# Fused attention, gated value layer and expert layer: x of a pair transposed one pair later, and weight transfers held back until the first value product

### What does this kernel compute?

```python
# attention: 4 batches x 8 heads, 576 positions, head size 64, 128 features
proj = x @ w_phi                                   # for q and for k
proj = proj - max(abs(proj), axis=-1)
phi = concat(exp(proj), exp(-proj))
kv, z = k_phi^T @ v, sum(k_phi over positions)
x = (q_phi @ kv) / (q_phi . z + 1e-6)              # -> x: 4 x 576 x 512
# gated value layer
gate = sigmoid(sum over k of conv_w[k] * x[s + k - 4])   # 5 taps, causal, per channel
y = (gate * (x @ w_val)) @ w_out
# expert layer: 8 experts, 512 -> 1024 -> 512; the expert of a row is the arg max
# of its logits, or that of the row before it where the local gate holds
out = p[e] * (relu(y @ w1[e]) @ w2[e])
```

### What does the change do?

`xo` gets a second buffer. The transposition of x of pair n moves from the step of pair n+1 to that of pair n+2; that of pair 14 is done ahead of the value stage as a turn of its own, and that of pair 15 stays behind the second value product. The count that the convolution of a pair waits for moves with it. SyncE's queue now waits for the first value product (`val_ok`), where it waited for `wog_made`, before it loads w_out and the first four weight chunks and writes the blank rows. The convolution stays on POOL whole.

```diff
--- before.py
+++ after.py
@@ -104,7 +104,7 @@
     a0 = base + SLOT
     kq_t = place("kq_t", [P, 2, 2, S], F32, a0)
     v_sb = place("v_sb", [P, 2, VW], F32, spot["kq_t"])
-    xo = place("xo", [P, (FULL + 1) * P], F32, spot["v_sb"])
+    xo = place("xo", [P, 2, (FULL + 1) * P], F32, spot["v_sb"])
     kvz = place("kvz", [P, 2, 2, KVW], F32, spot["xo"])
     wogt = place("wogt", [P, P], F32, spot["kvz"])
     q_phi = place("q_phi", [P, 2, G, P], F32, spot["wogt"])
@@ -302,11 +302,11 @@
         few_o_ok = sem("few_o_ok")
         few_out = sem("few_out")
 
-        ALL_TURNS = TURNS * PAIRS + 1
+        ALL_TURNS = TURNS * PAIRS + 2
 
         def x_turned(n):
 
-            return TURNS * n + 4 if n + 1 < PAIRS else ALL_TURNS
+            return TURNS * (n + 3) if n + 2 < PAIRS else TURNS * PAIRS + n + 3 - PAIRS
 
         CONSTS = 23
         PADT = 3
@@ -474,7 +474,7 @@
                 load_v(Step(0, n), n % 2, True)
                 if n == LATE_WVAL:
                     sp.dma_start(wval_sb[:], w_val.rearrange("(c p) n -> p c n", p=P)).then_inc(wval_in, 16)
-            sp.wait_ge(wog_made, 1)
+            sp.wait_ge(val_ok, 1)
             sp.dma_start(wout_sb[:], w_out.rearrange("(c p) n -> p c n", p=P)).then_inc(wout_in, 16)
             for i in range(STAGES):
                 load_chunk(i)
@@ -530,7 +530,7 @@
                                     pattern=[[-1, P]], channel_multiplier=1))
             for h in range(2):
                 rows = slice(h * HALF, (h + 1) * HALF)
-                chain(nc.gpsimd.memset(xo[rows, FULL * P + (1 - h) * HALF:FULL * P + (2 - h) * HALF], 0.0))
+                chain(nc.gpsimd.memset(xo[rows, :, FULL * P + (1 - h) * HALF:FULL * P + (2 - h) * HALF], 0.0))
             chain(nc.gpsimd.memset(padrow[:, 0:C], 0.0))
             chain(nc.gpsimd.memset(padrow[:, C + 1:ROW], 0.0))
             chain(nc.gpsimd.iota(padrow[:, C:C + 1].bitcast(I32), pattern=[[0, 1]], base=TOK,
@@ -647,7 +647,7 @@
 
                 pe.wait_ge(normed, n.times(1, 1))
                 for s in range(FULL + 1):
-                    ins = turn_halves(xo[:, s * P:(s + 1) * P], s * HALF)
+                    ins = turn_halves(xo[:, n.k % 2, s * P:(s + 1) * P], s * HALF)
                 return ins
 
             def turn_mixed(n):
@@ -740,8 +740,8 @@
                 if left >= 1:
                     project_q(n + 1)
                 banks_free(n, 1)
-                if not first:
-                    turn_x(n + (-1))
+                if n.k >= 2:
+                    turn_x(n + (-2))
                 turn_mixed(n).then_inc(turned, 1)
                 if left >= 2:
                     project_mixed(n + 2)
@@ -794,6 +794,8 @@
                                   [xs[b % 2][:, j, c, h * SH:(h + 1) * SH] for j in range(2)], c == 0, c == CT - 1)
                 ins.then_inc(val_ok, 1)
 
+            banks_free(Step(0, PAIRS), 0)
+            turn_x(Step(0, PAIRS - 2)).then_inc(turned, 1)
             pe.wait_ge(wv_lo, CT)
             pe.wait_ge(shifted_ok, PROJ * PAIRS)
             for b in range(B):
@@ -801,7 +803,7 @@
                 for i in range(2 * CT):
                     val(b, i)
                     if b == 0 and i == 1:
-                        banks_free(Step(0, PAIRS), 0)
+                        banks_free(Step(0, PAIRS), 1)
                         turn_x(Step(0, PAIRS - 1)).then_inc(turned, 1)
             pe.wait_ge(gated_ok, B * 2 * CT)
 
@@ -1045,9 +1047,9 @@
                     act.wait_ge(wog_made, 1)
                     nc.scalar.copy(wogt[:], num_ps[:, 0, 0:P]).then_inc(wog_ok, 1)
                 act.wait_ge(turned, n.times(TURNS, 2))
-                if not first:
-                    read_x(n + (-1))
-                    read_x_mixed(n + (-1))
+                if n.k >= 2:
+                    read_x(n + (-2))
+                    read_x_mixed(n + (-2))
                 exp_q_mixed(n).then_inc(turn_read, 1)
                 if first:
                     act.wait_ge(wog_made, 2)
@@ -1077,6 +1079,9 @@
                 g = gate[:, :, b * S:(b + 1) * S]
                 nc.scalar.activation(g, g, ACT.Sigmoid).then_inc(sig_ok, 1)
 
+            act.wait_ge(turned, ALL_TURNS - 1)
+            read_x(Step(0, PAIRS - 2))
+            read_x_mixed(Step(0, PAIRS - 2)).then_inc(turn_read, 1)
             sigmoid(0)
             act.wait_ge(turned, ALL_TURNS)
             read_x(Step(0, PAIRS - 1))
@@ -1223,11 +1228,11 @@
                 nc.vector.reciprocal(rden[:], rden[:]).then_inc(den_ok, 1)
                 dve.wait_ge(den_ok, n.times(3, 3))
                 for h in range(2):
-                    nc.vector.tensor_tensor(xo[:, 0:FULL * P].rearrange("p (s h d) -> p h s d", h=2, d=D)[:, h], full[:, h, :, 0:D],
+                    nc.vector.tensor_tensor(xo[:, n.k % 2, 0:FULL * P].rearrange("p (s h d) -> p h s d", h=2, d=D)[:, h], full[:, h, :, 0:D],
                                             rden[:, h * FULL:(h + 1) * FULL].unsqueeze(2).to_broadcast([P, FULL, D]), ALU.mult)
                 for h in range(2):
                     rows = slice(h * HALF, (h + 1) * HALF)
-                    ins = nc.vector.tensor_scalar(xo[rows, FULL * P + h * HALF:FULL * P + (h + 1) * HALF], mixed[rows, 0:D],
+                    ins = nc.vector.tensor_scalar(xo[rows, n.k % 2, FULL * P + h * HALF:FULL * P + (h + 1) * HALF], mixed[rows, 0:D],
                                                   rden[rows, MIX:G], None, ALU.mult)
                 ins.then_inc(normed, 1)
```

### What did one profiled run look like?

How to read it: one execution, slowest core, us unless ns; L and a number is a source line. 1 busy time by engine, 2 the same in 40 slices (tenths; PEclk the granted TensorE clock), 3 DMA queues, 4 the chain that set the end, 5 groups by cost and what they waited for, 6 DMA issues and landing times.

```text
span 519.6 us, 13578 instructions
## 1 busy us (share of the span) xinstructions
PE 497.4 (96%) x5610; PEld 425.2 (82%) x5610; DVE 304.3 (59%) x492; ACT 261.9 (50%) x450; POOL 222.2 (43%) x224
## 2 busy tenths in 40 slices
PE   6999999999979999999999999999999999999993
PEld 6889898989879997678888788888887777888872
DVE  4788888899866664386506568222465669322231
ACT  2666666767676313554626575222545758322320
POOL 3079999999999980437620001100010002100001
PEclk9999999999999999999999999999999999999998
DMA  8242544242994000007569499111471886111101
GB/s 280 79 146 75 161 139 145 74 143 77 325 372 165 1 0 2 1 0 244 223 244 343 141 352 340 41 40 48 130 288 38 349 307 245 42 49 50 42 21 45
DMA packets 31360, 75.48 MB, mean 145 GB/s; under 512 B 4159, under 2 KB 4415, under 8 KB 31296
## 3 DMA queue, kind: packets, MB, share of 16 engines
q1 hardware_dynamic: 25600, 60.37, 34.2%
q0 software_dynamic: 3104, 9.46, 4.7%
q10 hardware_dynamic: 2592, 4.74, 3.1%
HBM read 57.46 MB, written 17.55 MB: 144 GB/s over the span
## 4 chain that ended last, share of the span: by engine, by line
PE 63%; POOL 31%; DVE 2%; issue 1%; ACT 1%; POOLq 0%; DVEq 0%
POOL gate L572 18%; POOL tap L568 10%; PE turn L659 10%; PE turn L660 10%; PE turn L661 10%; PE num_ps L659 7%; PE num_ps L661 6%; PE num_ps L660 6%; PE pair_ps L878 3%; POOL gate L568 3%; PE turn L871 2%; PE kv_ps L923 1%; PE kv_ps L902 1%; PE kv_ps L769 1%; DVE shifted L1212 1%
## 5 line engine op out<-in xcount | busy, mean ns | idle before, releaser
L572 POOL TENSOR_TENSOR gate<-gate,tap 128x576 f32<-128x576 f32 x64 | 92.9, 1452 | 5.3
L616 POOL DMA_INDIRECT out_rows<-o_sb,meta_cur x18 | 18.7, 1039 | 143.7 <-DVE o_sb L1441 143.7
L1426 DVE TENSOR_TENSOR h_t<-pair_ps,h_t 128x512 fp32r<-128x512 f32 x36 | 24.9, 692 | 92.0 <-ACT h_t L1167 91.9
L659 PE MATMUL turn<-wts,h_t 128*128 128x512 f32 x144 | 60.2, 418 | 0.0
L659 PE MATMUL num_ps<-wts,y_t 128*128 128x512 f32 x144 | 59.6, 414 | 0.1
L660 PE MATMUL turn<-wts,h_t 128*128 128x512 f32 x144 | 57.0, 396 | 0.0
L1160 ACT ACTIVATE h_sb<-num_ps 128x512 f32<-128x512 f32 x36 | 21.6, 599 | 70.3 <-PE num_ps L661 70.3
L660 PE MATMUL num_ps<-wts,y_t 128*128 128x512 f32 x144 | 57.0, 396 | 0.0
L661 PE MATMUL turn<-wts,h_t 128*128 128x512 f32 x144 | 56.9, 395 | 0.0
L661 PE MATMUL num_ps<-wts,y_t 128*128 128x512 f32 x144 | 56.9, 395 | 0.0
L568 POOL TENSOR_SCALAR tap<-x_t,conv_sb 128x576 f32<-128x576 f32 x64 | 54.8, 856 | 0.0
(11 more groups left out here) (209 smaller groups left out, 1108.3 us busy)
## 6 DMA issues: line engine op xcount, KB each, us to landing
ring<-in_w SPq DMA_DIRECT2D x36, 512.0 KB, 6.8
stage<-in_w SPq DMA_DIRECT2D x28, 512.0 KB, 7.1
kq_t<-in_kq SPq DMA_DIRECT2D x15, 576.0 KB, 4.5
sorted_rows<-padrow SPq DMA_DIRECT2D x9, 771.0 KB, 13.9
v_sb<-in_v_aug SPq DMA_DIRECT2D x16, 325.0 KB, 2.9
ysl<-sorted_rows ACTq DMA_DIRECT2D x18, 257.0 KB, 2.7
wout_t<-in_w_out_t SPq DMA_DIRECT2D x1, 1024.0 KB, 8.7
wval_sb<-in_w_val SPq DMA_DIRECT2D x1, 1024.0 KB, 8.0
```

What stands on the lines that cost most here:

```text
L572: nc.gpsimd.tensor_tensor(g, g, tap[:, t % 2, :], ALU.add).then_inc(conv_step, 1)
L659: nc.tensor.matmul(dst, x[0], w[0], start=first, stop=False)
L1426: V.tensor_tensor(parts[1], proj_ps[half][:], parts[0].bitcast(F32), ALU.subtract).then_inc(ht_ok, 1)
```

### How long did it take before?

| | |
|---|---|
| measured time | 521.81 us, median of 3 runs (521.01 to 522.91) |
| profiled execution | 521.37 us, span 519.6 us, granted TensorE clock 0.995 |
| PE busy | 497.4 us (96%) |
| PE weight load busy | 425.2 us (82%) |
| DVE busy | 304.3 us (59%) |
| ACT busy | 261.9 us (50%) |
| POOL busy | 222.2 us (43%) |
| chain that ended last | PE 63%, POOL 31%, DVE 2% |

### What happened to the run time?

Change in run time: +1.7%.

The changed kernel takes 530.63 us, median of 4 runs (529.96 to 531.86); the kernel before took 522.36 us in the same comparison (521.01 to 522.96, 4 runs). The ratio is 1.017, with a 95% interval of 1.0141 to 1.0199: 8.3 us slower.

The account below looks back on a forecast made before the run. The prediction took POOL's convolution to bound the kernel up to the logits: 521.8 us plus 8.4 for its later start gives 530.2, plus 0.5 for a slower TensorE, 530.7 us, with a range of 528.0 to 534.5.

Parts of the forecast that it names:

- POOL bounds, not TensorE: Up to the logits: POOL's convolution, 16 pairs at 10.3 us each against 8.7 us per attention pair, sets the time.
- The start moves by 8.4 us, and POOL takes as long as before: POOL's convolution: x of pair 0 comes one 8.7 us step later, some 8.4 us net; the end moves to near 201.7 us.
- the wait of 0.3 us: Attention steps: TensorE's wait for x, 3.3 us in 11 steps, 0.3 us each, is taken away by the change.
- A faster attention only lengthens TensorE's wait: Value stage: time gained in the attention only lengthens the wait for the last sigmoid; TensorE had just 0.74 us idle there.
- 0.5 us for TensorE coming back slower: Last six value products: TensorE, idle some ten microseconds ahead of them, may come back slower; 0.5 us added.
- The other side: fewer collisions on POOL make up for the late start: POOL's taps: collisions with VectorE and DMA fall away, giving about 521 us; chances 0.03 faster, 0.04 within 0.3%.

### Why was the prediction right?

The main cause: POOL's convolution is the longest chain up to the logits, it never pauses, and the change lets it start one attention step later. In the profiles it starts 7.6 us and ends 7.0 us later (200.0 against 193.0 us), and then the tail from the last sigmoid to the logits is 2.4 us longer (15.4 against 13.0), because TensorE, idle for 15.9 us, works on at the lower clock. That makes 9.3 us in the profiles; the medians differ by 8.3 us (530.6 against 522.4), since the profiled execution of the kernel before was 1.0 us faster than its median. The late start alone, put into the kernel before, gave 531.5 us. The clock's part is shown in the tail of the profiles only: the two kernels that filled the wait with matmuls took 529.7 and 530.6 us, no clear gain over the changed one.

Point by point:

- *POOL bounds, not TensorE.* Right. Holding back POOL's first pair in the kernel before, and nothing else, gave 531.5 us, the time of the whole change. Giving the first seven pairs their x early again in the changed kernel gave 524.2 us. Two runs with less work on POOL show the same from the other side: pair 15 moved to VectorE in the changed kernel gave 524.1 us, pairs 14 and 15 gave 515.9.
- *The start moves by 8.4 us, and POOL takes as long as before.* The mechanism was right and the size 0.8 us too large in the profile: 7.56 us. A part of that is a slip of the sum: a step of 8.7 us with 0.3 us off each of two steps is 8.1, not 8.4. The rest is that more than the wait of 0.3 us went: the step of pair 1, which now has no x to transpose, took 7.93 us instead of 8.71, and in the next step the copy of x starts 3.92 us behind the first exponential of q where it was 4.44. All later steps are 0.5 us shorter (8.20 against 8.70), which moves TensorE and not POOL. POOL's stretch from first to last tap was 0.6 us shorter, 163.8 against 164.4 us.
- *A faster attention only lengthens TensorE's wait.* Right, and stronger than I had written, which was a wait of some ten microseconds: the value stage began 9.4 us earlier (143.3 against 152.7), and nearly all of it, with the 7.0 us of the late sigmoid, went into a wait of 15.9 us. The other 1.1 us went into a wait at the third product of the first batch, at 148 us.
- *0.5 us for TensorE coming back slower.* Right in kind, mis-sized: 2.4 us in this profile, 1.9 in another execution of the same kernel. With the wait filled by matmuls up to its end, the clock stayed up and the tail was 13.3 us. That 530.7 came within 0.1 us of 530.63 is luck twice over. This error, 1.9 us too little, and those of the start and of POOL's stretch, 0.8 and 0.6 us too much, leave 0.5 us: 8.9 us forecast, 9.4 in the profiles. And in the medians the increase was 8.3 us, 0.6 less than forecast, over a kernel before of 522.4 us, 0.6 more than the 521.8 that the sum started from.
- *The other side: fewer collisions on POOL make up for the late start.* It didn't happen: POOL's taps and additions took 161.2 us before and 160.3 after (92.9 + 54.8 + 13.5 and 95.0 + 51.8 + 13.5 us busy), so 0.6 to 0.9 us came back of the late start of 7.6. DMA's traffic, which the prediction named beside VectorE's, stretches nothing that the trace shows: in the kernel before, at a DMA share of 1.02 and more from 138 to 156 us, taps take 0.75 us except the two at 144.4 and 147.6 us (1.7 us), which run beside VectorE's subtractions. Both kernels have slow taps beside VectorE's subtractions of two operands in SBUF. The Trainium skill, page "SBUF — State Buffer", section "Who interferes with whom", says that such a VectorE instruction contends with a GpSimd one that reads SBUF, over ports that the two share and that are an exclusive lock. The trace agrees: a tap that takes 0.74 us alone takes 1.25 us in the kernel before at 172.9 us, when VectorE's subtraction of 171.5 us (1.96 us where it takes 0.75 alone) runs.
- *What I had not seen in the transfers.* They move neither the time of the kernel before clearly (523.8 with them held back alone, ratio 1.0019, 0.9996 to 1.0042) nor that of the changed one (531.0 with them put back). But that is because POOL hides them. Once two pairs of the convolution are off POOL, the kernel with the transfers held back is 5.7 us faster (513.9 against 519.7). The half of the change that had looked like bookkeeping pays as soon as TensorE sets the end, but about half of what TensorE gains in the profiles (5.3 of 10.0 us, and 4.7 of 9.6 with the convolution whole on POOL) is gained before 101 us, around a wait for instructions at 66 us, and not where the moved transfers lie.

What stays open: why TensorE waits for instructions twice in the expert layer, 2.3 us in all, when 70 matmuls are put in ahead; why kernels with x one pair late and the transfers early wait 3.2 to 3.8 us for instructions at 66 us, where the same kernels with the transfers held back don't; and how the 5.7 us split: in the profiles 7.7 of 10.0 us are waits for instructions, and how much of the rest is the clock behind them, no run separates.

### What carries over to other kernels?

When one engine works without a pause from its first input to the end of a stage, ask of every reordering when that first input comes; a deeper pipeline for the other engines is paid there once, in full, and can be had without it by delaying only the later items, whose results that engine has no use for yet (524.2 us instead of 530.6; the kernel before still took 522.1 beside it). Before easing one engine, look at how close the second is: here less than a microsecond, so that one pair off POOL alone gave nothing (522.9 us), a faster TensorE alone gave nothing (523.8 us), and a faster TensorE with two pairs off POOL gave 8.2 us (513.9 against 522.1). A wait made longer has a second price, the clock behind it, and a fill that ended 2.7 us before the wait did let the clock fall all the same, where one that reached up to its end kept it.

### What did the runs show of the hardware that I had not expected?

- A short wait is enough to lower TensorE's clock, and the clock may fall only after the work has begun again. With 2.7 us idle it was at 1.00 through the wait and at 0.50 from 204 to 206 us; with 4.1 us idle it fell to 0.66 and then 0.50 right behind it; with 0.7 us (the kernel before, 195 us) and 1.1 us (the changed kernel, 148 us) it stayed at 1.00. A wait for instructions of 2.0 us was followed by matmuls at 3.82 us for 72, against 2.53, in one kernel, and in the kernel before a wait as long was not. Behind the waits for the last sigmoid of 2.7 to 15.9 us the tail was 1.5 to 2.6 us longer each time. The Trainium skill, page "TensorE: Matmul & The Clock Gate", section "What's actually happening", has the same two levels, 1.2 and 2.4 GHz, with idleness bringing the lower one; the trace agrees in that the value products follow each other every 0.24 or every 0.13 us.
- TensorE can wait for instructions while the DMA engines are at full share. In the kernel before, with a DMA share of 1.02 to 1.06 beside the last attention steps, it waited 0.9, 1.2 and 2.0 us; with those transfers held back and nothing else changed, these waits were gone and the value stage began 3.3 us earlier. Full share alone doesn't bring such waits: the changed kernel has none from 310 to 330 us, at a share of 0.99 and 355 GB/s.
- One multiply and four multiply-adds of VectorE in place of POOL's nine instructions for a pair took POOL's end back by 7.6 us, not by the 9.5 us that this last pair takes on POOL in the changed kernel: POOL's other taps run beside more VectorE work, which stretches both (the multiply-adds took 0.93 to 1.82 us each, and 0.81 where POOL had nothing more to do).
